# Sliding-window attention before two token-mixing layers: attention by tiles of 128 queries over all heads, in place of head by head

## The chip, the cores and the metric

One program on one core of a Trainium2 chip. The metric is the device time of an execution in microseconds. Before the change three runs took 560.24, 561.93 and 563.65 us; the median is 561.93 us. "TensorE" is PE in the profile (its weight loads are PEld), VectorE is DVE, ScalarE ACT, GpSimd POOL, and SyncE (SP) issues the DMAs.

## The reference

All arrays are fp32. Batch B = 2, H = 8 heads, S = 768 tokens, D = 64, so a token has 512 channels.

```python
scores = (1 / sqrt(D)) * q @ k^T                     # q, k, v: (2, 8, 768, 64)
keep   = (key < n_sink) | (0 <= query - key < window)  # n_sink = 4, window = 128
a = exp(where(keep, scores, -1e9) - rowmax);  a = a / (sum(a) + 1e-9)
x = a @ v                                            # to (2, 768, 512)

h = relu(x @ w_in)                                   # 512 -> 1024; u, v = its two halves
v_n = (v - mean(v)) / sqrt(var(v) + 1e-6)            # over the 512 channels
v_s = w_spatial @ v_n + b_spatial                    # mixes the 768 tokens
y = (u * v_s) @ w_out                                # 512 -> 512

h = relu(y^T @ w_tok1) @ w_tok2                      # tokens 768 -> 256 -> 768
u2 = y + h^T
out = u2 + relu(u2 @ w_ch1) @ w_ch2                  # channels 512 -> 1536 -> 512
```

Both n_sink and window are read on the chip. Values that fit n_sink <= 32 and 1 <= window <= 128 take the path described here; a general path is in the program and isn't executed.

## The kernel before

Every product is made from two parts: an fp32 operand is split into a high part rounded to fp32r and a low part, the rest. `three` (L961 to L965) issues high x high, high x low and low x high; each `pe.matmul` has its own weight load. Writing the high part is one copy on ScalarE (or POOL), the low part one subtraction on VectorE (or POOL).

**Attention** goes by pairs of heads, head by head, and in a head by three groups G of two query tiles of 128 (48 groups). A loop over G, written out on each engine, fixes the order. Per tile `score(G)` multiplies the 64 rows of q of one head with 128, 256 or 288 columns of k: the tile's own block, the block before it and 32 sink columns stored between them (3 matmuls). VectorE adds the mask and takes the minimum in one instruction (L726), ScalarE takes exp with a running row sum (L543), VectorE adds epsilon and inverts (L735, L738), POOL scales the probabilities (L466). Three groups later `turn` transposes them on TensorE (176 transposes, L995, and 64 for the sinks, L1003), ScalarE and VectorE split the result into parts, and two heads later `values` multiplies v (stationary, 128 columns of which the other head's half are zeros) with the transposed probabilities: nine products of three matmuls a head, two of them with the 32 rows of the sinks. The result is x already transposed, channels on the partitions; ScalarE and VectorE split it.

**The dense layers** start after attention, in units, one bank of PSUM each: `v` and `u` (the two halves of w_in), `s` (spatial), `y` (w_out), `t` and `p` (token layer in and out), `h` (first channel layer). Four banks take turns; a unit's bank is free when ScalarE and VectorE have taken its two parts. The order is v0, u0, s0, v1, y0, u1, s1, t0, y1, p0, t1, first h, p1, then the rest. Units `u`, `s`, `p` and `h` have 384 columns, `v`, `y` and `t` 512. `p` needs y as fp32, transposed: VectorE adds y's parts up into v_sb and u_sb (`y_again`, L876), TensorE transposes them (L1132), ScalarE copies, VectorE adds them to the unit's result (L932). The channel layers run in four chunks of 384 tokens: for each of 12 hidden tiles one unit `h` (12 matmuls) and four accumulations into banks 4 to 7 (12 matmuls), one tile behind (`channel_down`). `finish` adds the residual on VectorE (L855, L859) and SyncE stores.

**Weights** come through three stage buffers by DMA; POOL splits each piece (`split_weight`, L475 and L477). The pieces of w_in are split during attention, all others wait for the phase that frees their place: w_spatial and w_out for the last value product, w_tok for the last `u` unit, w_ch1 for the last `y`, w_ch2 for the last `p`.

TensorE's first matmul waits for the masks' parameters, k's high part on VectorE (L766) and its low part on POOL (L485).

## Time and profile before

| | |
|---|---|
| median of three runs | 561.93 us (560.24 to 563.65) |
| span of the profiled execution | 566.9 us, 8134 instructions |
| what the page gives of that execution beside its span | nothing further; the span is 5.0 us above the median |
| first and last matmul | 10.3 us and 561.9 us |
| attention on TensorE | 10.3 to about 162 us |
| TensorE, VectorE, ScalarE, POOL busy | 542.5, 260.2, 178.7, 203.0 us |
| DMA | 27.57 MB, mean 49 GB/s |

A row of groups reads: line, engine, operation, output <- inputs, partitions x elements, count, busy time of the group together in us, mean duration of one in ns, and the engine's idle time just before them with what ended it. Matmuls overlap, and their ends are modelled, so the distance from one start to the next is what a matmul costs in a stream, not its mean duration. A row of the timeline or the chain gives a start, a length and what was merged into it. PEclk is the share of 2.4 GHz that the clock was granted by the records.

### The profile page before, as it was taken

To read this page: it belongs to the slowest core of one execution; us is meant where nothing else is said; L and a number is where in the kernel's file an instruction comes from. 1 tells how busy PE (TensorE), PEld (TensorE's weight loads), DVE (VectorE), ACT (ScalarE), POOL (GpSimd) and SP (SyncE) were. 2 spreads that over 40 slices of the span, in tenths; PEclk is the share of its full clock that TensorE was granted. 3 is DMA by queue.
4 is the path that set the end of the run, shared out by engine and by line. 5 is a ranking of instruction groups with operands and counts; after the bars stand their busy time and mean duration, and the time that the engine had idled before them with its cause. 6 is when DMAs were issued, how large, how long until landed. Compare 5 with 4: busy or idle time off the path is not lost. (4 is left out here: it accounts for less than half of the span.)

```text
span 566.9 us, 8134 instructions
## 1 busy us (share of the span) xinstructions
PE 542.5 (96%) x3096; PEld 506.9 (89%) x3096; DVE 260.2 (46%) x630; ACT 178.7 (32%) x449; POOL 203.0 (36%) x234
## 2 busy tenths in 40 slices
PE   2999999999999999999999995999999999999996
PEld 2788888888878999889998885999999999999996
DVE  6847888887724255322465397611131141113113
ACT  3537677776612411224112341411111111111110
POOL 5835777666619740004800295393000000000000
PEclk9999999999989999999999997999999999999999
DMA  6303321211034030000210041040010010001001
GB/s 211 132 2 108 107 94 46 84 41 48 0 115 122 19 103 1 1 0 2 72 40 1 3 136 56 20 132 17 1 57 0 1 36 20 1 0 57 1 0 57
DMA packets 13578, 27.57 MB, mean 49 GB/s; under 512 B 1632, under 2 KB 5984, under 8 KB 13536
## 3 DMA queue, kind: packets, MB, share of 16 engines
q1 hardware_dynamic: 13536, 27.01, 15.1%
q8 instruction: 26, 0.43, 0.3%
q14 instruction: 16, 0.13, 0.1%
HBM read 23.86 MB, written 3.15 MB: 48 GB/s over the span
## 5 line engine op out<-in xcount | busy, mean ns | idle before, releaser
L963 PE MATMUL bank<-R 128*128 128x384 f32 (+6 forms) x2808 | 515.1, 339 | 12.9 <-POOL R L485 10.3
L963 PEld LDWEIGHTS bank<-R 128*128 128x128 f32 (+2 forms) x2808 | 474.2, 193 | 39.4 <-issue 12.6
L949 DVE SCALAR_TENSOR_TENSOR R<-bank,R 128x384 fp32r<-128x384 f32 (+1 forms) x52 | 29.3, 566 | 158.1 <-ACT R L669 158.1
L669 ACT ACTIVATE R<-bank 128x384 fp32r<-128x384 f32 (+1 forms) x64 | 33.2, 518 | 208.2 <-PE bank L963 208.2
L477 POOL TENSOR_TENSOR R<-stage,R 128x512 fp32r<-128x512 f32 (+1 forms) x42 | 67.3, 1602 | 3.5
L466 POOL TENSOR_SCALAR probs<-probs,rsum 128x288 f32<-128x288 f32 (+1 forms) x96 | 49.2, 525 | 42.7 <-DVE rsum L738 42.7
L475 POOL TENSOR_SCALAR R<-stage 128x512 fp32r<-128x512 f32 (+1 forms) x42 | 33.2, 790 | 68.0 <-PE bank L963 54.8
L543 ACT ACTIVATE probs<-masked,least 128x288 f32<-128x288 f32 (+1 forms) x96 | 47.6, 500 | 1.2 <-DVE least L726 1.2
L726 DVE CUSTOM_DVE_ANT_0 masked<-bank,masks 128x288 f32<-128x288 f32 (+1 forms) x96 | 37.9, 419 | 18.2 <-PE bank L963 17.2
L554 ACT ACTIVATE R<-bank 128x512 fp32r<-128x512 f32 (+1 forms) x48 | 26.9, 561 | 47.9 <-PE bank L995 47.9
L745 DVE TENSOR_TENSOR R<-bank,R 128x512 fp32r<-128x512 f32 (+1 forms) x48 | 30.8, 641 | 13.7 <-ACT R L554 13.7
L995 PE MATMUL bank<-ident,probs 128*128 128x128 f32 x176 | 32.6, 308 | 0.0
L995 PEld LDWEIGHTS bank<-ident,probs 128*128 128x128 f32 x176 | 20.2, 151 | 7.8 <-issue 6.0
L915 DVE TENSOR_TENSOR out_sb<-bank,brow 128x384 f32<-128x384 f32 x16 | 8.9, 554 | 35.6 <-PE bank L963 35.6
L518 POOL TENSOR_TENSOR R<-v_sb,R 128x512 fp32r<-128x512 f32 x12 | 15.1, 1305 | 23.3 <-ACT R L660 23.3
L635 ACT ACTIVATE R<-u_sb 128x384 fp32r<-128x384 f32 x16 | 8.4, 526 | 43.9 <-DVE u_sb L921 43.9
L893 DVE BATCH_NORM_STATS2 stats<-v_sb 128x6 f32<-128x512 f32 x12 | 8.3, 693 | 24.2 <-ACT v_sb L650 19.2
L952 DVE TENSOR_TENSOR R<-bank,R 128x512 fp32r<-128x512 f32 x12 | 8.3, 692 | 23.9 <-ACT R L669 23.9
L543 ACT ACTIVATION_READ_ACCUMULATOR probs<-masked,least 128x1 f32 x96 | 18.4, 192 | 0.0
L735 DVE TENSOR_SCALAR sums_e<-sums 128x2 f32<-128x2 f32 x48 | 18.1, 376 | 0.2 <-ACT probs L543 0.2
L924 DVE TENSOR_TENSOR R<-u_sb,R 128x384 fp32r<-128x384 f32 x16 | 13.0, 811 | 9.5 <-ACT R L635 9.5
L451 POOL TENSOR_TENSOR R<-k_raw,R 128x896 fp32r<-128x896 f32 x7 | 14.6, 2089 | 4.9 <-DVE R L766 4.9
(61 smaller groups left out, 263.1 us busy)
## 6 DMA issues: line engine op xcount, KB each, us to landing
k_raw<-kT SPq DMA_DIRECT2D x8, 448.0 KB, 4.2
q_raw<-qT SPq DMA_DIRECT2D x8, 384.0 KB, 3.5
v_raw<-vL SPq DMA_DIRECT2D x16, 192.0 KB, 2.4
stage<-w_c SPq DMA_DIRECT2D x8, 384.0 KB, 3.1
stage<-w_c SPq DMA_DIRECT2D x12, 256.0 KB, 2.6
outT<-out_sb SPq DMA_DIRECT2D x16, 192.0 KB, 2.0
stage<-w_sp SPq DMA_DIRECT2D x6, 384.0 KB, 4.0
stage<-w_in SPq DMA_DIRECT2D x8, 256.0 KB, 4.4
```

What stands on the lines that cost most here:

```text
L466: pool.tensor_scalar(probs[:, t % NPROB, 0:w], probs[:, t % NPROB, 0:w], rsum[:, t % 12:t % 12 + 1], 1.0, ALU.mult, ALU.mult).then_inc(nor ...
L475: pool.tensor_scalar(hi, raw, 1.0, 1.0, ALU.mult, ALU.mult).then_inc(w_hi_ready, 1)
L477: pool.tensor_tensor(lo, raw, hi, ALU.subtract).then_inc(w_lo_ready, 1)
L543: act.activation(probs[:, t % NPROB, 0:w], masked[:, t % 4, 0:w], ACT.Exp, bias=least[:, t % 12:t % 12 + 1], scale=-1.0, accum_out=sums[:, ...
L554: act.activation(pt_hi[h][:, a:z], tr_bank[G % 2][:, 0:z - a], ACT.Copy)\
L669: act.activation(dst, bank[:, 0:w], f).then_inc(hi_ready, 1)
L726: dve.tensor_tensor_reduce(masked[:, t % 4, 0:w], score_bank[t % 2][:, 0:w], masks[:, m:m + w], 1.0, 3e38, ALU.add, ALU.min, least[:, t % ...
L735: dve.tensor_scalar(sums_e[:, c:c + 2], sums[:, c:c + 2], EPS_SUM, None, ALU.add)\
L745: dve.tensor_tensor(pt_lo[h][:, a:z], tr_bank[G % 2][:, 0:z - a], pt_hi[h][:, a:z], ALU.subtract).then_inc(pt_lo_ready, 1)
L949: ins = dve.scalar_tensor_tensor(out=hl[1][i], in0=bank[:, 0:w], scalar=0.0, in1=hl[0][i], op0=ALU.max, op1=ALU.subtract)
L963: ins = pe.matmul(out, x, y, start=first and m == 0, stop=last and m == 2, skip_group_check=skip)
L995: last = pe.transpose(tr_bank[G % 2][:, at_:at_ + P], probs[:, t % NPROB, c:c + P], ident[:, :])
```

## The change

Attention runs by tiles of 128 queries of one batch, over all eight heads. There are 12 tiles, 96 steps of one head each, and 24 further steps; 8 steps are a window.

- q and k arrive twice, once for partitions 0 to 63 and once for 64 to 127. The stationary operand holds q's high part above and its low part below (`q_st`, VectorE, `q_prepare`), the moving one k's high part twice, then k's low part twice (`k_prepare`, POOL). A score is two matmuls of 128 rows, 288 columns wide (128 for the first tile of a batch). k is kept in two places that alternate, with the sinks between them.
- exp has no running sum, and the probabilities aren't scaled or split. They are transposed two at a time for two heads (176 transposes), copied as fp32 by ScalarE and VectorE in turn. The sink columns of four heads are gathered by ScalarE into one 128 x 128 tile and transposed once (16 transposes).
- Values are fp32 matmuls, the transposed probabilities being stationary, v with a column of ones and one of zeros (66 columns) moving; 176 of them, and 16 of 264 columns for the sinks of four heads. The column of ones yields the row sum. VectorE adds epsilon, inverts and scales (`x_out`).
- x now has tokens on the partitions. It is transposed on TensorE (48 transposes) and split by ScalarE and VectorE.
- The first dense layer (all v and u units, with the layer statistics, the normalising on VectorE, the root and the splitting on POOL) runs in quarters between the heads, from window 2 to window 14, in two banks of its own.
- The dense units go batch by batch side by side: s0, s1, y0, y1, t0, t1, p0, p1, then h. In `p` y isn't rebuilt: its two parts are multiplied as fp32r with the identity into the unit's own bank, so u2 comes out of one accumulation.
- The channel layers run in three chunks of 512 tokens, with three hidden buffers in place of two.
- SBUF is one arena laid out by hand; w_spatial's first half may be split after the last score.
- The second order of loads and the general path are rewritten; the latter isn't executed.

```diff
-TURN_LAG = 3
-VALUE_LAG = 2
-NV = 4
-NPROB = 8
+DV = D + 2
+GV = 4 * DV
+TURN_LAG = 2
+VALUE_LAG = 4
+N_PROB, N_MASKED, N_PT = 8, 4, 3
+CHUNK = 512
+N_CHUNK = B * S // CHUNK
+N_HCH = 3
+def turn_step(m):
+    return 2 * m + 1 + TURN_LAG
+def value_step(m):
+    return 2 * m + 1 + VALUE_LAG
+def x_turn_step(t):
+    return H * t + H - 1 + VALUE_LAG + 2
+WINDOWS = {
+    2: ["v0"], 3: ["v1"], 4: ["v2", "u00"], 5: ["v3", "u01"], 6: ["v4", "u02", "u03"],
+    7: ["v5", "u10"], 8: ["v6", "u11"], 9: ["v7", "u12", "u13"], 10: ["v8", "u20"],
+    11: ["v9", "u21"], 12: ["v10", "u22", "u23"], 13: ["v11", "u30", "u31"], 14: ["u32", "u33"],
+}
+N_STEP = 8 * (max(WINDOWS) + 1)
...
-        for kind, b in ("v0", "u0", "s0", "v1", "y0", "u1", "s1", "t0", "y1", "p0", "t1", "h0", "p1"):
+        units = []
+        for b in range(B):
+            units += [("s", b, c, d) for c in range(2) for d in range(KT)]
+        for b in range(B):
+            units += [("y", b, s) for s in range(NT)]
+        for b in range(B):
+            units += [("t", b, j) for j in range(TOK // P)]
+        for b in range(B):
+            units += [("p", b, c, d) for c in range(2) for d in range(KT)]
+        units += [("h", c, f) for c in range(N_CHUNK) for f in range(NF)]
...
+            def k_prepare(g):
+                t, half = divmod(g, 2)
+                c0 = 0 if t % 2 == 0 else P + SINKS
+                hs = slice(4 * half, 4 * half + 4)
+                raw = k_raw[:, g % 2, :].rearrange("p (h c) -> p h c", c=P)
+                if g >= 2:
+                    pool.wait_ge(s_k[g % 2], 16 * (g // 2 + 1))
+                    if g >= 4:
+                        pool.wait_ge(scored, 4 * (g - 1))
+                    pool.tensor_scalar(k_hi[:, hs, c0:c0 + P], raw, 1.0, 1.0, ALU.mult, ALU.mult).then_inc(k_high_done, 1)
+                pool.wait_ge(k_high_done, g + 1)
+                pool.tensor_tensor(k_lo[:, hs, c0:c0 + P], raw, k_hi[:, hs, c0:c0 + P], ALU.subtract).then_inc(k_ready, 1)
...
-            def normalise(G):
-                g, k = G // 3, G % 3
-                pool.wait_ge(rsum_ready, G + 1)
-                for i in (2 * k, 2 * k + 1):
-                    t = NT * g + i
-                    w = window_of(i)[1]
-                    pool.tensor_scalar(probs[:, t % NPROB, 0:w], probs[:, t % NPROB, 0:w], rsum[:, t % 12:t % 12 + 1],
-                                       1.0, ALU.mult, ALU.mult).then_inc(normed, 1)
+            def root(t):
+                pool.wait_ge(rstd_in, t + 1)
+                pool.tensor_tensor(rstd[:, t % 2:t % 2 + 1], rstd[:, t % 2:t % 2 + 1], pw, ALU.pow).then_inc(rstd_out, 1)
+            def split_vn(t):
+                b, i = divmod(t, NT)
+                pool.wait_ge(normed, t + 1)
+                pool.tensor_scalar(vn_hi[b][:, i, :], v_sb[:, t % 2, :], 1.0, 1.0, ALU.mult, ALU.mult).then_inc(vn_high_done, 1)
+                pool.wait_ge(vn_high_done, t + 1)
+                pool.tensor_tensor(vn_lo[b][:, i, :], v_sb[:, t % 2, :], vn_hi[b][:, i, :], ALU.subtract).then_inc(vn_ready, 1)
...
+            def q_prepare(g):
+                raw = q_raw[:, g % 2, :]
+                dve.wait_ge(s_q[g % 2], 16 * (g // 2 + 1))
+                if g >= 2:
+                    dve.wait_ge(scored, 4 * (g - 1))
+                dve.tensor_scalar(q_st[:, g % 2, :], raw, -float(D) ** -0.5, None, ALU.mult).then_inc(q_high_done, 1)
+                dve.wait_ge(q_high_done, g + 1)
+                dve.scalar_tensor_tensor(out=q_st[D:P, g % 2, :], in0=raw[D:P, :], scalar=-float(D) ** -0.5,
+                                         in1=q_st[D:P, g % 2, :], op0=ALU.mult, op1=ALU.subtract).then_inc(q_ready, 1)
...
+            def x_out(g):
+                t, half = divmod(g, 2)
+                got = x_bank[half][:, 0:GV].rearrange("p (h c) -> p h c", c=DV)
+                se, rs = sums_e[:, 4 * half:4 * half + 4], rsum[:, 4 * half:4 * half + 4]
+                dve.wait_ge(valued, 2 * g + 2)
+                dve.tensor_scalar(se.unsqueeze(2), got[:, :, D:D + 1], EPS_SUM, None, ALU.add).then_inc(sums_done, 1)
+                dve.wait_ge(sums_done, g + 1)
+                dve.reciprocal(rs, se).then_inc(rsum_done, 1)
+                dve.wait_ge(rsum_done, g + 1)
+                if t >= 2:
+                    dve.wait_ge(turned, turn_index[("x", t - 2)] + 1)
+                dve.tensor_tensor(x_nat[:, t % 2, 256 * half:256 * half + 256].rearrange("p (h c) -> p h c", c=D),
+                                  got[:, :, 0:D], rs.unsqueeze(2).to_broadcast([P, 4, D]), ALU.mult).then_inc(x_nat_ready, 1)
+            def x_low(t):
+                part, i = divmod(t, 3)
+                dve.wait_ge(x_hi_ready, t + 1)
+                dve.tensor_tensor(x_lo[part % 2][:, :, P * i:P * i + P],
+                                  tr_bank[turn_index[("x", t)] % 2][:, :].rearrange("p (k c) -> p k c", c=P),
+                                  x_hi[part % 2][:, :, P * i:P * i + P], ALU.subtract).then_inc(x_lo_ready, 1)
...
-                    three(score_bank[t % 2][:, 0:w], (q_hi[a][row, own], q_lo[a][row, own]),
-                          (k_hi[a][row, c:c + w], k_lo[a][row, c:c + w]), True, True).then_inc(scored, 1)
+                q = q_st[:, g % 2, P * (n % 4):P * (n % 4) + P]
+                pe.matmul(score_bank[n % 2][:, 0:w], q, k_hi[:, h, 0:w], start=True, stop=False)
+                pe.matmul(score_bank[n % 2][:, 0:w], q, k_lo[:, h, 0:w], start=False, stop=True).then_inc(scored, 1)
...
-                for at_, (bank, c0, width, sinks, j, pc) in list(enumerate(products))[part * k:part * k + part]:
-                    first = h == 0 and bank not in [p_[0] for p_ in products[:at_]]
-                    if first and bank == 1 and n:
-                        pe.wait_ge(x_lo_ready, 2 * n - 1)
-                    if sinks and not any(p_[3] for p_ in products[:at_]):
-                        pe.wait_ge(ps_lo_ready, g + 1)
-                    dst = (xa_banks[n % 2], xb_bank)[bank][:, c0:c0 + width]
-                    rows = slice(0, SINKS if sinks else P)
-                    hi, lo = (ps_hi, ps_lo) if sinks else (pt_hi, pt_lo)
-                    last = three(dst, (v_hi[g % NV][rows, j, :], v_lo[g % NV][rows, j, :]),
-                                 (hi[h][rows, pc:pc + width], lo[h][rows, pc:pc + width]), first, False, True)
...
+            def turn_sinks(g):
+                n = turn_index[("sink", g)]
+                wait_turn_bank(n)
+                pe.wait_ge(gathered, sink_n[g] + 1)
+                pe.transpose(tr_bank[n % 2][:, 0:P], p_cat[:, :], ident[:, :]).then_inc(turned, 1)
+            def turn_x(t):
+                n = turn_index[("x", t)]
+                wait_turn_bank(n)
+                pe.wait_ge(x_nat_ready, 2 * (t + 1))
+                pe.wait_ge(x_settled, 16 * (t + 1))
+                for k in range(KT):
+                    ins = pe.transpose(tr_bank[n % 2][:, P * k:P * k + P], x_nat[:, t % 2, P * k:P * k + P], ident[:, :])
+                ins.then_inc(turned, 1)
+            def values(m):
...
+                at_ = 0
+                for head in (2 * m, 2 * m + 1):
+                    h, place = head % H, head % 4
+                    for _, slot in blocks(t):
+                        ins = pe.matmul(bank[:, DV * place:DV * place + DV], p_t[:, m % N_PT, at_:at_ + P],
+                                        v_sl[:, slot, DV * h:DV * h + DV], start=m % 2 == 0 and at_ == 0, stop=False,
+                                        skip_group_check=True)
+                        at_ += P
+                if ("sink", g) in turn_index and m % 2:
+                    if g % 2 == 0 and t % NT == 2:
+                        pe.wait_ge(s_vs, 16 * (t // NT + 1))
+                    pe.wait_ge(pt_sink, sink_n[g] + 1)
+                    ins = pe.matmul(bank[:, 0:GV], p_ts[:, sink_n[g] % 2, :], vs_sl[:, GV * (g % 2):GV * (g % 2) + GV],
+                                    start=False, stop=True, skip_group_check=True)
+                ins.then_inc(valued, 1)
...
+            for n in range(N_STEP):
...
+                count = quanta_by(n) - (quanta_by(n - 1) if n else 0)
+                if n < N_HEAD:
+                    score(n)
+                for _ in range((count + 1) // 2):
+                    next(quarters)
+                for m in range(N_PAIR):
+                    if turn_step(m) == n:
+                        turn_pair(m)
+                        if ("sink", m // 2) in turn_index and m % 2:
+                            turn_sinks(m // 2)
+                for _ in range(count // 2):
+                    next(quarters)
+                for m in range(N_PAIR):
+                    if value_step(m) == n:
+                        values(m)
+                for t in range(TILES):
+                    if x_turn_step(t) == n:
+                        turn_x(t)
...
-                    pe.wait_ge(y_f_ready, NT * (b + 1))
-                    for m in range(HALF // P):
-                        ins = pe.transpose(banks[NW + n % NW][:, P * m:P * m + P],
-                                           y_f[b][:, HALF // P * u[3] + m, P * u[2]:P * u[2] + P], ident[:, :])
-                    ins.then_inc(y_turned, 1)
+                    for m in range(NT // 2):
+                        s = NT // 2 * c + m
+                        pe.matmul(out[:, P * m:P * m + P], y_hi[b][:, s, own], identr[:, :], start=m == 0, stop=False,
+                                  skip_group_check=True)
+                        pe.matmul(out[:, P * m:P * m + P], y_lo[b][:, s, own], identr[:, :], start=False, stop=False,
+                                  skip_group_check=True)
...
+                    own, cols = slice(P * f, P * f + P), slice(CHUNK * c, CHUNK * c + CHUNK)
+                    for k in range(KT):
+                        ins = three(out[:, :], wc1_hi[:, k, own], wc1_lo[:, k, own], up_hi[:, k, cols], up_lo[:, k, cols],
+                                    k == 0, k == KT - 1)
...
+        x = x.reshape(B, H, NT, P, D).transpose(0, 2, 4, 1, 3).reshape(TILES, D, H * P)
+        return np.concatenate([x, x], axis=1)
...
+    v_one = np.concatenate([v, ones, nothing], axis=3)
+    sink_k = k[:, :, 0:SINKS, :].transpose(0, 3, 1, 2).reshape(B, D, H * SINKS)
+    sink_v = np.zeros((B, 4, SINKS, 2, 4, DV), np.float32)
+    for h in range(H):
+        sink_v[:, h % 4, :, h // 4, h % 4, :] = v_one[:, h, 0:SINKS, :]
```

## Rows read from the trace of the kernel before

**Rows 1.** the page: busy us, share of the span, instructions.

```profile
PE 542.5 (96%) x3096; PEld 506.9 (89%) x3096; DVE 260.2 (46%) x630; ACT 178.7 (32%) x449; POOL 203.0 (36%) x234
```

**Rows 2.** stages: busy time and instructions of each engine, PEclk, DMA share, GB/s.

```profile
0.00:10.30 10.30, 0.00 (x0) 0.00 (x0) 6.94 (x21) 2.65 (x3) 5.27 (x17) 1.00 0.65 216
10.30:44.00 33.70, 33.19 (x129) 28.57 (x129) 20.38 (x71) 17.22 (x53) 20.31 (x28) 1.00 0.24 79
44.00:162.00 118.00, 117.71 (x832) 102.94 (x831) 94.59 (x310) 80.81 (x240) 75.82 (x109) 1.00 0.19 64
163.00:562.00 399.00, 391.56 (x2136) 375.38 (x2136) 135.18 (x224) 77.42 (x152) 101.57 (x82) 0.99 0.12 36
```

**Rows 3.** end chain; timeline of TensorE: start us, us, what.

```profile
366.04 195.81 PE bank L963 x1128
...
222.72 31.48 PE L963 MATMUL bank<-R 128*128 128x512 f32 x138
```

**Rows 4.** timeline of TensorE's weight loads near 154 us.

```profile
153.79 0.46 PEld L995 LDWEIGHTS bank<-ident,probs 128*128 128x128 f32 x4
...
154.22 0.25 PEld L1003 LDWEIGHTS bank<-ident,probs 128*128 128x128 f32 x2
...
154.44 1.45 PEld L963 LDWEIGHTS bank<-R 128*128 128x128 f32 x9
```

**Rows 5.** timeline of TensorE, transposes early and late in attention.

```profile
19.93 1.12 PE L995 MATMUL bank<-ident,probs 128*128 128x128 f32 x4
20.84 0.63 PE L1003 MATMUL bank<-ident,probs 128*128 128x128 f32 x2
...
150.44 0.66 PE L995 MATMUL bank<-ident,probs 128*128 128x128 f32 x4
...
150.93 0.38 PE L1003 MATMUL bank<-ident,probs 128*128 128x128 f32 x2
```

**Rows 6.** TensorE groups, 44 to 162 us: xcount | busy, mean ns.

```profile
L963 PE MATMUL bank<-R 64*128 64x288 f32 x156 | 27.6, 309 | 0.0
...
L963 PE MATMUL bank<-R 32*128 32x256 f32 x90 | 18.5, 310 | 0.0
```

**Rows 7.** timeline of TensorE and stage sums around its longest wait.

```profile
349.46 0.88 PE L1132 MATMUL bank<-ident,u_sb 128*128 128x128 f32 x3 [6.46 <-DVE R L949]
...
340.00:366.00 26.00, 18.82 (x100) 17.68 (x99) 19.30 (x25) 8.94 (x19) 10.01 (x8) 0.87 0.10 31
```

**Rows 8.** ScalarE and POOL, groups by shape, whole span.

```profile
L543 ACT ACTIVATE probs<-masked,least 128x288 f32<-128x288 f32 x64 | 33.3, 524 | 0.5 <-DVE least L726 0.5
...
L477 POOL TENSOR_TENSOR R<-stage,R 128x512 fp32r<-128x512 f32 x24 | 31.6, 1317 | 2.0
...
L475 POOL TENSOR_SCALAR R<-stage 128x512 fp32r<-128x512 f32 x24 | 15.4, 643 | 15.7 <-PE bank L963 15.7
```

**Rows 9.** VectorE, groups by shape, whole span (columns as in rows 6).

```profile
L726 DVE CUSTOM_DVE_ANT_0 masked<-bank,masks 128x288 f32<-128x288 f32 x64 | 27.2, 454 | 13.4 <-PE bank L963 13.3
...
L735 DVE TENSOR_SCALAR sums_e<-sums 128x2 f32<-128x2 f32 x48 | 18.1, 376 | 0.2 <-ACT probs L543 0.2
...
L906 DVE TENSOR_SCALAR v_sb<-v_sb,mv,rstd 128x512 f32<-128x512 f32 x12 | 5.7, 542 | 1.5 <-POOL rstd L515 1.5
...
L713 DVE SCALAR_TENSOR_TENSOR R<-q_raw,R 128x768 fp32r<-128x768 f32 x8 | 8.6, 1076 | 0.0
L893 DVE BATCH_NORM_STATS2 stats<-v_sb 128x6 f32<-128x512 f32 x12 | 8.3, 693 | 24.2 <-ACT v_sb L650 19.2 <-issue 5.0
...
L738 DVE RECIPROCAL rsum<-sums_e 128x2 f32<-128x2 f32 x48 | 7.9, 165 | 1.6
...
L726 DVE DVE_READ_ACCUMULATOR2_ANT least<- 128x1 f32 x96 | 7.8, 81 | 0.0
...
L758 DVE TENSOR_TENSOR R<-bank,R 128x512 fp32r<-128x512 f32 x8 | 5.5, 682 | 0.1
...
L755 DVE TENSOR_TENSOR R<-bank,R 128x256 fp32r<-128x256 f32 x8 | 3.3, 416 | 3.7 <-ACT R L565 3.7
```

1660 lines of the change are left out of this document (741 added, 919 removed).

## The prediction, made before the changed kernel was built

> **What bounds the kernel now.** I read the busy line first, then the stages, then the spacing of TensorE's instructions inside a stage. TensorE is busy for 96% of the span, no other engine for half of it [rows 1]. By stages [rows 2] there is a start of 10.3 us without a matmul, attention from 10.3 to 163 us, and the dense layers from 163 us to the end. In both TensorE has an instruction running nearly always, so its spacing from start to start is what counts. In the dense layers it follows the columns: 1128 matmuls of 384 columns follow each other in 195.81 us, 173.6 ns each, and 138 of 512 columns in 31.48 us, 228 ns each [rows 3]. Both lie on 13 ns + 0.42 ns a column, which gives 133 ns for 288 columns. Narrow ones don't follow this: six fp32 weight loads for transposes start within 0.65 us, 108 ns each [rows 4], and a 128-column matmul can't outrun its load. So: 512 columns 228 ns, 384 columns 174, 288 columns 133, 128 columns 108.
>
> Attention has two losses on top. First, the page records no lower clock before 44 us (PEclk 1.00), but only 129 matmuls run in the 33.7 us from 10.3, against 832 in the 118 us after: 261 ns against 142 ns [rows 2]. Four transposes need 0.91 us at 19.93 and 0.49 us at 150.44 [rows 5]; a factor near two is the lower level, 1.2 GHz against 2.4. At 142 ns the 129 would have taken 18.3 us, so the slow start costs 15.4 us. Second, a 64-row score matmul of 288 columns has 27.6/156 = 177 ns of busy time after 44 us against the 133 of its columns, a 32-row one of 256 columns 18.5/90 = 206 ns against 121 [rows 6]. I read this as a loss where the number of rows changes (128 to 64 to 128, 32 for the sinks). A last loss lies in the dense layers: 6.46 us of waiting for a VectorE result at 349 us, with the clock at a mean of 0.87 over the 26 us around it [rows 7].
>
> **The dense layers after attention.** Spatial (16 units of 18 x 384), second layer (12 x 12 x 512) and token layer in (4 x 18 x 512) keep their work: 288 x 0.1736 + 144 x 0.228 + 72 x 0.228 = 50.0 + 32.8 + 16.4 = 99.2 us. Token layer out: its 96 matmuls of 384 stay (16.7 us); its 48 transposes (5.2 us) become 96 fp32r matmuls of 128 columns against the identity (10.4 us): 27.1 us. Channel chunks of 512: 1152 matmuls of 384 (200.0 us) become 864 of 512 (197.0 us), a gain of only 3.0 us, since the columns are the same and just 288 fixed parts of 13 ns go. Sum 323.3 us. The same list before, without the first layer, gives 99.2 + 21.9 + 200.0 = 321.1 us. The first layer, 144 x 0.228 + 192 x 0.1736 = 32.8 + 33.3 = 66.1 us, leaves this stage, and so does the wait at 349 us: y is no longer added up on VectorE into u_sb for transposing, and both batches' y, t, p units alternate so that each unit waits for something two or more units old. The wait and the slow clock behind it cost 6.5 + (26 x 0.13) = 9.9 us, all of which I count as gained. What could be late in its place is POOL's splitting of weights: a 512-column piece is 1.32 + 0.64 = 1.96 us [rows 8], and the twelve of the first channel layer (23.5 us) lie beside t and p (43 us), so it is hidden; without that cover it would cost up to 23 us.
>
> The end: the last matmul ends at 561.85 us [rows 3], 5.0 us before the span's end; the last additions grow from 384 columns to 512, 0.55 to 0.69 us (0.416 at 256 columns, 0.682 at 512 [rows 9]), with five in a row on the path: 6 us with the store.
>
> **The attention stage with the first layer in it: TensorE.** Scores: stacking hi over lo in 128 rows makes three matmuls two: 160 x 0.133 + 32 x 0.108 = 24.8 us, with no change of row groups. Transposes: 176 of probabilities, 16 of gathered sinks (64 before), 48 of x (new) = 240 x 0.108 = 25.9 us. The first layer: 66.1 us. Values: 432 fp32r matmuls go; 176 fp32 matmuls of 66 columns and 16 of 264 columns come. The trace has no fp32 matmul that isn't a transpose, so this is bounded. Lower end: like the fp32 transposes, which load the same 128 x 128, 0.108 us [rows 4]. Upper end: four passes each with its own load, 0.432 us. I take the geometric mean, 0.216 us (twice the nearest row): 38.0 us, and 0.4 us for the wide ones (ends 0.12 and 0.5): 6.4 us. TensorE sum 24.8 + 25.9 + 66.1 + 44.4 = 161.2 us.
>
> What the Trainium skill says here stands by itself. Its page FP8 and Floating Point Precision (TensorE Precision Notes) says that true fp32 goes through the array in four passes, and Perfetto Trace Analysis (Engine Utilization) halves the output rate for a low-and-high fp32 pass. No row here shows either; if each pass loads its weights anew, the values cost 76 us, the rival of the dear fp32 matmul below.
>
> **The same stage: other engines.** A window of 8 steps has one tile of 8 heads. VectorE [rows 9]: masks 8 x (0.454 + 0.081) = 4.3; two copies of transposes, between 0.54 and 0.69, 1.2; sums, reciprocal (0.17) and scaling from PSUM, 2 x (0.376 + 0.17 + 0.416) = 1.9; low half of x 0.69; q twice (0.54 + 0.72, the latter 1.076 x 512/768) = 2.5; layer statistics and normalising 0.69 + 0.33 + 0.54 = 1.6. Together 12.2 us. TensorE per window: 16 scores 2.1, 22 transposes 2.4, values 4.3, v 2.7, one u 2.1 = 13.6 us, with two u 15.7. So TensorE leads by 10%, no more, once the dense work has begun. ScalarE has 8 x 0.524 and some eight copies near 0.5, 8.5 us; POOL two splits of k (3.9), one of v (2.0), 5.9 us [rows 8] and a small root, and 9.8 in the first four windows, where it also splits w_in. Neither leads. DMA: k and q come doubled, 48 x 256 KB, and v 3.2 MB: 16 MB in 150 us, 107 GB/s where the first 10.3 us moved 216 [rows 2], behind a ring of two; nothing on the path waits for it.
>
> The loops are in a fixed order, so a step in which VectorE is heavy (x_low, which waits for ScalarE's x_high, then q_prepare, then statistics: 3.5 us before the next mask) can hold a score up behind its two banks. I charge 0.8 us a window, 10 us in all (ends 0 and 40).
>
> Slow start: without dense work in windows 0 and 1 TensorE needs 8.8 us a window at the full level and 17.6 at the half, which is 10.3 + 1 + 35 = 46 us, near the 44 us at which the rate doubled before. I leave the loss as it was, 16 us (ends 0 and 18). What the Trainium skill has on it: TensorE: Matmul & The Clock Gate (Part 4) says that transposes don't count as activity for the clock. The 0.49 us for four in [rows 5] only shows them running at the full level among matmuls. If it holds, the start with its thin scores stays slow at least until the first layer joins at step 16, which is the value taken.
>
> Before the first score, q's two operations now come ahead of the masks on VectorE: 1 us later. Between the stages the spatial weights wait for the last score and are split in 6 x 1.55 us beside windows 13 and 14 (11 us): 3 us lost.
>
> **Sum.** 10.3 + 1 + 161.2 + 10 + 16 + 3 = 201.5 us to the end of the stage (before 163.05, without the first layer). + 323.3 + 6 = 530.8 us against the span of 566.9. The profiled span was 5.0 us over the median of the three runs (561.93; the page gives no other time for this execution), so I take off the same: 526 us, 6.4% less. Of the 36 us, 28 are attention's (152.7 us for itself before, now 201.5 - 10.3 - 66.1 = 125.1), and 8 the dense layers' (the wait and its clock, less 2 us of token layer out and 1 at the end).
>
> **Rivals.** (1) Dear fp32 matmuls: four passes with a load each. For it: it is the literal meaning of full precision. Against: transposes of the same fp32 data cost one load. It adds 176 x 0.216 = 38.0 us and 16 x 0.1 = 1.6: 565.6 us, slower than before. The point from which it decides is (561.9 - 526)/176 = 0.20 us more, 0.42 us a matmul. If a pass took the 0.206 us of the 32-row matmul [rows 6], a matmul would be 0.82 us and the time 632 us. Chance 0.18 (0.15 slower, 0.03 same). (2) VectorE becomes the bound: fp32 matmuls as cheap as transposes (19 us less), so windows are set by 12.2 us of VectorE. At the 80% that it kept up between 44 and 162 us (94.6 of 118 [rows 2]) its 146 us need 182, which is no gain over my sum; at 95% they need 154, and 10.3 + 1 + 154 + 11 for windows 13 and 14 + 3 + 4 of slow start + 329.3 - 5 = 508 us. Chance 0.17. (3) The order holds TensorE up: a step takes 2.1 us by way of mask, exp, transposes and values, where my sum has (161.2 + 10 + 16 - 11)/96 = 1.8; 10.3 + 1 + 202 + 11 + 3 = 227 us to the stage's end: 552 us. For it: ScalarE and VectorE alternate on every tile. Against: lags of two steps each (3.4 us) over some 1.3 us of work. Chance 0.12. (4) Channel chunks don't gain: 3 us more, inside the forecast.
>
> **Numbers.** Forecast 526 us, chance 0.5, rivals 0.18, 0.17, 0.12, and 0.03 for anything else. Range 505 to 562: below it the VectorE-bound case at its best, above it rival 1 at its full price. 0.5% (2.8 us) is about what can be told from no change. Faster 0.77 (nearly all of the forecast and of rivals 2 and 3), same 0.06 (the upper ends of these, and 0.03 of rival 1), slower 0.17 (the rest of rival 1, and 0.02 of the unnamed).
>
> **What would show it.** The rate of the channel stage: 864 matmuls in 197 us. The spacing of the fp32 value matmuls, 0.11, 0.22 or 0.43 us, decides most. The end of the first layer near 201 us; VectorE below 85% in windows 4 to 11; no gap above 3 us after it; four transposes in 0.9 us at the start and 0.5 us later. The forecast is wrong if the fp32 spacing exceeds 0.42 us, or if TensorE's idle or stretched time in the stage is above 40 us.

## The result, and the profile after

The changed kernel takes 547.23 us (median of 4 runs, 545.71 to 548.6), the kernel before beside it 561.77 us (560.24 to 563.65): a ratio of 0.971 (the two medians alone give 0.974), with a 95% interval of 0.965 to 0.976. It is faster, by 2.9%. The forecast was 526 us, so less than half of the gain came. The profiled execution took 545.71 us for a span of 543.9.

The page of the kernel after, busy line (as [rows 1]); the last two lines are the busy tenths of TensorE and VectorE in 40 slices:

```profile
span 543.9 us, 7218 instructions
PE 509.3 (94%) x2712; PEld 445.5 (82%) x2712; DVE 227.7 (42%) x559; ACT 132.4 (24%) x279; POOL 183.4 (34%) x204
...
PE   1888899999999997999999999999999999999995
...
DVE  6677776687667422755322133111123111321114
```

TensorE has 384 matmuls fewer than before (2712 against 3096), and as many weight loads, and is still busy for 94% of the span. This line looks like that of a kernel bound by TensorE, and it misled me: a busy TensorE instruction can be one that is stretched, and the short waits are 6% of the span. The stages say more (kernel after, columns as in [rows 2]): start, windows 0 and 1, windows 2 to 10, the last windows, all dense layers, and nearly the whole of the channel layers.

```profile
0.00:6.50 6.50, 0.00 (x0) 0.03 (x1) 2.10 (x3) 2.41 (x3) 2.28 (x9) 1.00 0.64 191
6.50:33.20 26.70, 18.16 (x88) 16.72 (x88) 19.90 (x72) 7.80 (x20) 20.07 (x21) 1.00 0.60 203
33.20:166.30 133.10, 123.48 (x844) 111.64 (x844) 97.27 (x296) 60.72 (x143) 62.83 (x68) 1.00 0.30 93
166.30:206.70 40.40, 36.17 (x221) 33.04 (x222) 17.02 (x50) 14.15 (x32) 20.58 (x27) 0.99 0.17 49
206.70:538.20 331.50, 331.46 (x1560) 284.06 (x1560) 88.33 (x135) 47.36 (x84) 77.61 (x82) 0.99 0.12 36
339.00:537.00 198.00, 198.00 (x858) 161.00 (x857) 35.77 (x55) 21.50 (x36) 22.08 (x24) 1.00 0.07 23
```

Attention and the first layer end at 206.7 us (forecast 201.5), the dense layers take 331.5 us (forecast 323.3), and 5.7 us follow them (forecast 6). In windows 2 to 10 TensorE lacks 9.6 us of being busy and VectorE works 73% of the time. The waits of TensorE in the kernel after (us in total, times, longest):

```profile
PE bank L894 <- DVE small L714: 16.0, 14, 3.9
PE bank L894 <- DVE q_st L705: 6.5, 1, 6.5
PE bank L879 <- POOL wsp_lo L508: 3.2, 1, 3.2
```

The wait of 6.46 us for y [rows 7] is gone. The largest is now that of a score for the mask before it (L714), which frees its bank. The timeline of the kernel after at the end of one window shows how it comes about (start us, us, instruction, in brackets the idle time before it and what ended it):

```profile
86.82 0.65 PE L934 MATMUL bank<-ident,x_nat 128*128 128x128 f32 x4
...
87.44 0.30 PE L895 MATMUL bank<-k_lo,q_st 128*128 128x288 f32 x1
...
87.51 0.60 ACT L590 ACTIVATE x_hi<-bank 128x512 fp32r<-128x512 f32 x1 [0.88 <-PE bank L934]
...
88.14 0.69 DVE L741 TENSOR_TENSOR x_lo<-bank,x_hi 128x512 fp32r<-128x512 f32 x1 [1.38 <-ACT x_hi L590]
...
88.75 0.42 DVE L703 TENSOR_SCALAR q_st<-q_raw 128x512 fp32r<-128x512 f32 x1
...
89.20 0.69 DVE L705 SCALAR_TENSOR_TENSOR q_st<-q_raw,q_st 64x512 fp32r<-64x512 f32 x1
...
89.92 0.69 DVE L749 BATCH_NORM_STATS2 small<-v_sb 128x6 f32<-128x512 f32 x1
...
90.98 0.46 DVE L714 CUSTOM_DVE_ANT_0 masked<-bank,masks 128x288 f32<-128x288 f32 x1
...
91.59 0.30 PE L894 MATMUL bank<-k_hi,q_st 128*128 128x128 f32 x1 [0.77 <-DVE small L714]
```

The score of L895 at 87.44 is finished at 87.74, but its mask comes at 90.98, and the next score but one needs its bank. VectorE first stands idle for 1.38 us for ScalarE's high part of x, then does the low part, two operations for q and the statistics, 2.84 us. This is the heavy stretch that the prediction names (3.5 us before the next mask); it priced it at 0.8 us a window. Here the values fill most of the delay, and 0.77 us of idle time are left. Of the 16.0 us of such waits 6.4 lie in windows 0 and 1, and 2.2 at their end; the others are single waits of 0.7 to 1.4 us.

### The profile page after: what moved, and what is told of

The parts are those of the page before. It is cut to its first block, busy times and chain, and to the rows that moved or that the text cites. A ratio compares the mean times of both kernels' runs of the same rounds, so it can differ in the third digit from the quotient of the medians.

```text
span 543.9 us, 7218 instructions
## 1 busy us (share of the span) xinstructions
PE 509.3 (94%) x2712; PEld 445.5 (82%) x2712; DVE 227.7 (42%) x559; ACT 132.4 (24%) x279; POOL 183.4 (34%) x204
## 4 chain that ended last, share of the span: by engine, by line
PE 81%; DVE 7%; issue 5%; POOL 3%; ACT 2%; DMA 1%; DVEq 0%; SPq 0%; ACTq 0%; POOLq 0%
PE bank L879 22%; PE bank L881 22%; PE bank L880 22%; PE bank L952 5%; PE bank L918 2%; PE bank L894 2%; DVE masked L714 2%; PE bank L895 2%; ACT x_hi L590 1%; DVE q_st L703 1%; PE bank L934 1%; POOL wsp_lo L508 1%; DVE q_st L705 1%; PE bank L1112 1%; DVE small L749 1%
## 5 line engine op out<-in xcount | busy, mean ns | idle before, releaser
L559 ACT ACTIVATE probs<-masked,small 128x288 f32<-128x288 f32 (+1 forms) x96 | 47.4, 510 | 90.0 <-DVE small L714 87.5
L879 PE MATMUL bank<-up_hi,wc_hi 128*128 128x512 f32 x144 | 57.0, 396 | 0.0
L880 PE MATMUL bank<-up_lo,wc_hi 128*128 128x512 f32 x144 | 56.9, 395 | 0.0
L881 PE MATMUL bank<-up_hi,wc_lo 128*128 128x512 f32 x144 | 56.8, 394 | 0.0
L879 PE MATMUL bank<-hch_hi,wc_hi 128*128 128x512 f32 x144 | 56.7, 394 | 0.0
L881 PE MATMUL bank<-hch_hi,wc_lo 128*128 128x512 f32 x144 | 56.6, 393 | 0.0
L894 PE MATMUL bank<-k_hi,q_st 128*128 128x288 f32 (+1 forms) x96 | 35.0, 367 | 22.5 <-DVE small L714 16.0
L880 PE MATMUL bank<-hch_lo,wc_hi 128*128 128x512 f32 x144 | 56.0, 389 | 0.0
L714 DVE CUSTOM_DVE_ANT_0 masked<-bank,masks 128x288 f32<-128x288 f32 (+1 forms) x96 | 39.5, 426 | 22.5 <-PE bank L895 19.0
L952 PE MATMUL bank<-v_sl,p_t 128*128 128x66 f32 x352 | 47.2, 277 | 0.0
L952 PEld LDWEIGHTS bank<-v_sl,p_t 128*128 128x128 f32 x352 | 46.1, 200 | 0.3
L880 PEld LDWEIGHTS bank<-hch_lo,wc_hi 128*128 128x128 f32 x144 | 27.1, 188 | 6.2
```

Source lines behind the costliest of these rows:

```text
L559: act.activation(probs[:, n % N_PROB, 0:w], masked[:, n % N_MASKED, 0:w], ACT.Exp, bias=least[:, n % 8:n % 8 + 1], scale=-1.0).then_inc(ex ...
L714: dve.tensor_tensor_reduce(masked[:, n % N_MASKED, 0:w], score_bank[n % 2][:, 0:w], masks[:, m:m + w], 1.0, 3e38, ALU.add, ALU.min, least[ ...
L879: pe.matmul(out, a_hi, b_hi, start=first, stop=False, skip_group_check=skip)
L880: pe.matmul(out, a_hi, b_lo, start=False, stop=False, skip_group_check=skip)
L881: return pe.matmul(out, a_lo, b_hi, start=False, stop=last, skip_group_check=skip)
L894: pe.matmul(score_bank[n % 2][:, 0:w], q, k_hi[:, h, 0:w], start=True, stop=False)
```

## Experiments

All times are medians; the kernel before ran beside each. Its own runs spread from 560 to 570 us and their median moves between 560.6 and 566.3 us from one session to the next, while a version of the changed kernel spreads over 3 us only. So changed kernels are compared among themselves, in microseconds. In a diff, `[...]` stands for an index that is left out.

**The kernel before once more**, unchanged.

> The kernel before, unchanged, looked at again. Theory A (my forecast took the wrong base): the changed kernel's execution took 545.71 us for a span of 543.9, 1.8 us more than its span. If the same 1.8 us lie around every span, the profiled execution of before (span 566.9) took some 568.7 us, 7 us over the median of 561.8, because its slow start was long. Then this look shows a span near 560 us and TensorE's rate doubles earlier than 44 us, some 14 us earlier (near 30 us). Theory B: profiling always adds some 5 us to before. Then the span is near 566.9 again and the rate doubles near 44 us again. Time by either: ratio 1.00 within 0.5%.

566.21 us (560.15 to 569.19), ratio 1.002 [0.995, 1.008]; its profiled execution took 566.04 us for a span of 564.2. So the time is the span and some 1.8 us, here as in the kernel after. The profiled execution of before (span 566.9) thus lay near 568.7 us, among the slowest of its kernel. The rate of TensorE doubled at 38.3 us in the repeated one, not near 30 or near 44.

**The changed kernel once more**, unchanged.

> The changed kernel, unchanged. Both theories: ratio to before 0.97, time 545.5 to 549. Its four runs fell into two pairs (545.7, 545.9 and 548.5, 548.6). Theory A says that the pairs differ by how long the clock stays low (at the start, where it rose 28 us into the span, or after the gap of 3.6 us ahead of the spatial layer), so a look at the longer kind shows a later rise. A rival: the 512-column matmuls differ between executions (232 ns here against 228 before); then the channel layers' 200 us change instead.

546.69 us (545.97 to 547.8), ratio 0.974 [0.967, 0.981]. In this profile the rate rises at 28.8 us (28.3 in the first), windows 0 and 1 take 27.6 us (26.7), and the channel layers as long as before. That speaks against the rival, a changed spacing of the 512-column matmuls, and isn't enough to show the theory, since the execution was none of the longer kind.

**Channel chunks of 384 in the changed kernel:**

```diff
-CHUNK = 512
+CHUNK = 384
```

> The changed kernel with the channel layers in four chunks of 384 tokens (undoes that part alone): 1152 matmuls of 384 columns in place of 864 of 512. By the prediction's rows (174 and 228 ns) it is 3 us slower. By the spacing measured in the changed kernel (231.8 ns for 512, 175 for 384) 1152 x 0.175 = 201.6 against 200.3 us, and the last additions are 1 us shorter: no difference beyond 0.5 us. If the long 512 spacing is the place of the operands and not their width, the 384 ones show more than 175 ns too.

547.16 us (546.3 to 549.22), against 546.69 of the same session: no difference that can be told. The channel layers take 201.1 us with 384, and 199.6 with 512; the end behind the last matmul is 0.9 us shorter.

**The low part of x behind the next mask**, which is the test of the VectorE order:

```diff
                 for t in range(TILES):
-                    if x_turn_step(t) == n:
+                    if x_turn_step(t) == n - 1:
                         x_low(t)
```

The operation then stands one step later in VectorE's written order, behind the masks of the next step.

> The changed kernel with one instruction moved: VectorE takes x's low half (x_low) one step later, behind the next score's mask, so it no longer waits for ScalarE's x_high ahead of that mask. The windows 2 to 10 exceed TensorE's own work by 1.5 to 3.4 us each, 18 us together, of which 0.6 to 2.5 us are one gap behind x's transposes. Theory: these gaps are VectorE's order; 0.7 to 1.2 us a window go, 7 to 12 us in all, 536 to 541 us. Rival: VectorE has too much work in a window (11 to 13.6 us of 13 to 17), so the wait comes back at the next step and the gain is under 3 us.

530.1 us (528.31 to 531.48), ratio 0.944 [0.937, 0.951]: 16.6 us, from one instruction's place. Windows 2 to 10 and TensorE's longest wait of this kernel:

```profile
31.50:154.80 123.30, 121.50 (x846) 112.31 (x845) 94.83 (x299) 62.00 (x143) 63.48 (x71) 1.00 0.33 103
```

```profile
PE bank L894 <- DVE small L714: 8.5, 6, 4.9
```

The same matmuls need 123.3 us instead of 133.1, TensorE is busy for 98.5% of them, and the waits on masks fall from 16.0 to 8.5 us; 7.4 of these 8.5 lie in windows 0 and 1. The rest of the gain is 1.6 us in windows 0 and 1, 1.8 in the last windows and 2.9 in the dense layers, where this run has no low clock behind the hand-over: its gap there is 2.6 us, and the clock didn't fall.

**The identity matmuls of token layer out alone, in the kernel before.** The `y_again` of VectorE, its transposes and the addition go; two matmuls against the identity take their place:

```diff
+ pe.matmul(out[:, P*m:P*m+P], y_hl[b][i][...], identr[:, :], start=m == 0 and i == 0, stop=False)
...
- pe.transpose(banks[NW + n % NW][...], y_f[b][...], ident[:, :])
- y_again(b)
```

> The kernel before with one part of the change alone: in the token layer out y's two parts are multiplied with the identity into the unit's own bank (96 matmuls of 128 columns in place of 48 transposes), and y is no longer added up on VectorE. The prediction: the wait of 6.46 us and the slow clock behind it (some 3.4 us) go, 5.2 us of matmuls come: 4.7 us faster, 555.9 us beside the 560.5 level. Rival: something else is late at the same place (t's low part on VectorE, or the splitting of w_tok2), so the wait stays in part and it is no faster, or 5 us slower.

563.48 us (556.2 to 565.79), ratio 0.991 [0.984, 0.999]. The place where TensorE had waited 6.46 us, in this kernel:

```profile
325.00:352.00 27.00, 27.00 (x165) 25.56 (x164) 7.51 (x13) 6.12 (x12) 14.07 (x11) 1.00 0.27 82
```

No idle time and no low clock. Fastest run against fastest (556.2 and 560.2) it is 4.0 us, medians 2.8. Two profiled executions in which the rate rose at the same time agree: this one (38.5 us) has a span of 558.7, the repeated one of before (38.3 us) 564.2; 5.5 us, of which 1.7 are a lower clock at the end of attention that this run doesn't have.

**The first layer with high x high alone in the changed kernel**, two thirds of its matmuls left out (44 us of TensorE's work; the output lacks the two cross products):

```diff
- ins = three(out[:, :], x_hi[...], x_lo[...], win_hi[...], win_lo[...], k == 0, k == KT - 1)
+ ins = pe.matmul(out[:, :], x_hi[part % 2][:, k, own], win_hi[:, k, FH:FF], start=k == 0, stop=k == KT - 1)
```

> The changed kernel with the first dense layer computed from one product of the three (high x high alone; the others are left out), its units still between the heads: 2/3 of 66.1 us, 44 us less TensorE work in windows 2 to 14, everything else the same. If TensorE alone bounds the stage: 44 us less, 503 us. Theory: the windows had TensorE work of 10.9 to 15.4 us against 11 to 13.6 us of VectorE, so VectorE soon takes over at some 12 us a window: windows 2 to 10 lose 10 to 18 us, the last three 12 us: 517 to 525 us. Rival, order: with less filling, each wait in the fixed order shows more, and the gain is below 20 us.

548.98 us (547.71 to 549.38), ratio 0.971 [0.962, 0.980]: nothing gained with 44 us of work less. Windows 2 to 10 of it, and its longest waits:

```profile
36.70:171.30 134.60, 110.87 (x699) 97.74 (x699) 97.33 (x296) 60.63 (x143) 61.96 (x68) 0.89 0.28 92
```

```profile
PE bank L894 <- DVE small L714: 28.3, 22, 6.8
PE bank L879 <- POOL wsp_lo L508: 10.1, 1, 10.1
```

The windows take 134.6 us, as with all matmuls; the freed time turned into waits and into a granted clock of 0.89. The lower clock is a part of that: 0.89 over 134.6 us is 14.8 us of TensorE's clock lost, so this run alone doesn't part the waits from the clock. Together with the run that moved x_low (the same matmuls, 9.8 us less in these windows) the reading is this: TensorE did not set the pace of the changed kernel, nor did VectorE's load (97.3 of 134.6 us); its order did.

**The pieces of w_spatial split earlier**, one a step from step 97:

```diff
- if n >= N_HEAD + 8 and n % 2 == 0 and EARLY + (n - N_HEAD - 8) // 2 < EARLY + NT:
-     split_weight(EARLY + (n - N_HEAD - 8) // 2)
+ if N_HEAD + 1 <= n < N_HEAD + 1 + NT:
+     split_weight(EARLY + n - N_HEAD - 1)
```

> The changed kernel with POOL splitting the first half of w_spatial in steps 97 to 102, one piece a step, in place of steps 104 to 114, every second. Theory: the gap of 3.6 us ahead of the spatial layer and the 6.8 us at the lower clock behind it (3.4 us lost) go: 6 to 7 us, 540 us. Rival: POOL then normalises v later, and the last units of the first layer wait for it instead: under 2 us.

542.62 us (541.03 to 543.48), ratio 0.960 [0.950, 0.969]: 4 us, where 6 to 7 were expected. In the kernel after the hand-over looked so, chain of waits and then TensorE's timeline:

```profile
205.46 1.00 POOL wsp_lo L508
206.46 0.24 issue
206.70 0.66 PE bank L879
```

```profile
206.70 0.66 PE L879 MATMUL bank<-wsp_hi,vn_hi 128*128 128x384 f32 x1 [3.23 <-POOL wsp_lo L508]
...
211.96 0.52 PE L880 MATMUL bank<-wsp_lo,vn_hi 128*128 128x384 f32 x1
212.28 0.48 PE L881 MATMUL bank<-wsp_hi,vn_lo 128*128 128x384 f32 x1
212.60 0.34 PE L879 MATMUL bank<-wsp_hi,vn_hi 128*128 128x384 f32 x1
212.77 0.34 PE L880 MATMUL bank<-wsp_lo,vn_hi 128*128 128x384 f32 x1
```

A wait of 3.2 us, and behind it matmuls 0.32 us apart until 212.60, 0.17 after it: 18 of them in 5.9 us where 3.1 would do. The gap costs nearly its own length again. With the earlier splits both are gone; the wait at this place is 0.9 us, for ScalarE's u_sb. The last windows are 2.3 us shorter and the dense layers 2.8; in the profiled execution windows 0 to 10 are 3 us longer, as its clock rose at 21.8 us and fell twice again before 39 us.

**Both of these, and the masks ahead of q at the start:**

```diff
-            q_prepare(0)
             build_masks()
+            q_prepare(0)
```

(SyncE likewise loads the masks' inputs ahead of q and k.)

> Three edits together: x_low one step later, w_spatial split earlier, and at the start the mask parameters loaded and the masks built before q is prepared. After x_low alone (530.1 us) the clock no longer falls ahead of the spatial layer; its gap is 3.2 us. Theory: the gap of 3 us goes, and the first masks come 1 to 2 us earlier: 525 to 527 us. Rival: the start is bound by the low clock and not by the masks: 1 us at most there, 527 to 529.

526.75 us (526.0 to 526.9), ratio 0.933 [0.924, 0.941]. The two single gains make 20.7 us and the three together 19.9, but the single gains can't be added: both hold the same 2.8 us of the dense layers, the low clock behind the hand-over. Against the kernel with x_low alone moved, the profile says what the other two bring: windows 0 and 1 are 4.5 us shorter and the first score is 2.3 us later, so some 2.2 us are the third edit's, and 1.5 us in the last windows for the earlier splits. That the result is the 526 us of the forecast is chance; its sum had other errors in it (below).

**The first layer with high x high alone again, on that kernel** (same edit as above; cross products left out, so its output is not that of the reference).

> The first dense layer from one product of the three again (the other two left out, 44 us of TensorE work), now on top of the three edits that gave 526.75 us. Theory: without the wait for x_high ahead of the mask the stage is bound by TensorE and can follow its work until VectorE (12 us a window) sets it: the windows 2 to 10 go from 123 us to some 108, the last three from 37 to 25: 500 us, if the clock stays up. Rival: the fixed order itself is the bound, as with the same cut before (549 us against 547, and the clock fell seven times): 520 us or more.

506.4 us (506.32 to 507.46), ratio 0.902 [0.898, 0.907]: of 44 us, 20.3 show now.

```profile
29.90:141.70 111.80, 97.70 (x702) 87.73 (x701) 95.50 (x296) 60.78 (x142) 63.52 (x70) 0.98 0.34 111
```

With the order mended TensorE's work does set a part of the time. Less than half of what was left out shows; VectorE is now busy for 95.5 of 111.8 us (85%) and may hold the rest, but no run shows that.

**The high part of q on ScalarE**, on the kernel with all three edits:

```diff
- dve.tensor_scalar(q_st[:, g % 2, :], raw, -float(D) ** -0.5, None, ALU.mult).then_inc(q_high_done, 1)
+ act.activation(q_st[:, g % 2, :], q_raw[:, g % 2, :], ACT.Copy, scale=-float(D) ** -0.5).then_inc(q_high_done, 1)
```

> The three edits, and q's high part made by ScalarE (24% busy) in place of VectorE: 24 x 0.5 us less on VectorE, 24 x 0.6 more on ScalarE. Theory, TensorE bound now: the windows exceed TensorE's own work by 0.4 to 1.8 us, 9 us together, so at most 3 us go, 524 to 526.5 us. Rival, VectorE bound: 1 us a window, 12 us.

523.37 us (522.78 to 523.63), ratio 0.932 [0.926, 0.936]: 3.4 us, a little more than the theory's 3 and far from the rival's 12. The profile has 2.0 of them in windows 2 to 10.

**Filling matmuls at the start**, to raise the clock sooner, on the kernel with all three edits (30 before the first score, 3 a step for 16 steps):

```diff
+ fill(30)
...
+ if n < 2 * H:
+     fill(3)
```

> The three edits, and filling matmuls of the identity with itself on TensorE: 30 ahead of the first score (from some 2 us on) and 3 in each of the first 16 steps; nobody reads their result. Windows 0 and 1 now take 20.6 us for 10 us of TensorE work at the full level, the rate doubling at 26 us. Theory: TensorE's low level costs 6 to 8 us there and activity ends it: the rate doubles before 15 us and the time is 519 to 522 us. Rival: these windows wait for masks and exps, not for TensorE: the fillings (48 x 0.1 us) cost as much as they give, 525 to 528.

533.79 us (531.76 to 534.23), 7 us slower. The windows of this kernel before the first score and after it:

```profile
2.00:8.50 6.50, 6.50 (x30) 6.35 (x30) 5.43 (x25) 1.27 (x3) 1.89 (x2) 1.00 0.80 262
...
8.60:37.60 29.00, 28.09 (x136) 27.93 (x136) 14.69 (x50) 9.55 (x21) 17.74 (x19) 1.00 0.53 179
```

TensorE is busy from 2 us on with 0.9 us of breaks behind the first score, and matmuls still start 0.2 us apart and more until 36.8 us, against 26.1 us without the fillings. Both the theory and the rival were wrong: this early work didn't raise the clock sooner, and windows 0 and 1 took 8.5 us more, not the 48 x 0.1 us of the rival: at the lower level a filling takes 0.2 us (30 in 6.50 us).

**The same in the kernel before** (34 matmuls of 128 columns ahead of its first score).

> The kernel before with 34 such filling matmuls ahead of its first score. Theory A (the executions of before lie at 560 and at 566 to 569 us because the rate doubles at different times, 38.3 and 44.2 us in the two profiled ones of 566.0 and some 568.7): with the clock up at the start the two levels become one, and below: 15 us less than the longest, 550 to 554 us. Rival: it falls again as soon as the scores with their waits begin, since activity in the first groups is what decides: 558 to 568, two levels as before.

565.98 us (560.41 to 569.27), ratio 1.008 [1.002, 1.013]. The spread stays. In its profile the fillings keep TensorE busy from 1.9 to 9.4 us, and the rate rises at 29.0 us. So the spread isn't made by a lack of early matmuls.

**Four operands moved in SBUF by 32 fp32 columns (128 bytes)**, on the kernel with q on ScalarE:

```diff
-A_WSP = 0
-A_WC1 = 0
+A_WSP = 32
+A_WC1 = 32
```

(w_out and w_tok1 lie behind w_spatial and move with it.)

> The version of 523.37 us (three edits and q's high part on ScalarE) with w_spatial, w_out, w_tok1 and w_ch1 32 columns further on in SBUF. Why: 512-column matmuls start 232 ns apart in the changed kernel and 227 to 228 in the one before, whatever other engines do, and the spacing depends on which operands are read; in the kernel before all operands lie at multiples of 512 columns, in the changed one the first region does and the others are 32 columns off. Theory, relative place: the channel-up, spatial and second-layer matmuls then start 227 to 228 ns apart (174 for 384 columns), 2 to 3 us less, 520.5 to 521.5 us, the channel layers 198 us instead of 199.6. Rival: w_in and x, both in the shifted regions, show 232 to 235 too, so relative place is not it: no change.

518.1 us (517.85 to 518.27), ratio 0.919 [0.913, 0.925]: 5.3 us less than before the edit, all of it in the dense layers (328.7 and 322.8 us), and the fastest version of those that compute the whole, 29 us under the changed kernel. One product of the second channel layer in the kernel after, then in this one:

```profile
458.25 0.39 PE L879 MATMUL bank<-up_hi,wc_hi 128*128 128x512 f32 x1
458.48 0.39 PE L880 MATMUL bank<-up_lo,wc_hi 128*128 128x512 f32 x1
458.70 0.39 PE L881 MATMUL bank<-up_hi,wc_lo 128*128 128x512 f32 x1
458.94 0.40 PE L879 MATMUL bank<-up_hi,wc_hi 128*128 128x512 f32 x1
```

```profile
442.15 0.39 PE L885 MATMUL bank<-up_hi,wc_hi 128*128 128x512 f32 x1
442.38 0.39 PE L886 MATMUL bank<-up_lo,wc_hi 128*128 128x512 f32 x1
442.61 0.39 PE L887 MATMUL bank<-up_hi,wc_lo 128*128 128x512 f32 x1
442.83 0.39 PE L885 MATMUL bank<-up_hi,wc_hi 128*128 128x512 f32 x1
```

Three matmuls start within 0.69 us in the one and within 0.68 in the other; over the whole channel layers it is 199.6 us against 195.65, so 231 and 226.5 ns a matmul. The kernel just before this edit has the spacings of the kernel after, so the edit made the difference. The gain is about twice what was expected, and why is open: of the three products of hch with w_ch2, neither of which moved, two went from 231 to 227 ns as well, while those of w_in and x in the first stage stay at 232.

**The kernel before, one more profile**, to see what parts its fast executions from its slow ones.

> The kernel before once more, one look. Theory A: the time follows the moment at which TensorE's rate doubles at the start, half a microsecond for each microsecond: 44.2 us gave a span of 566.9, 38.3 us 564.2. A look at the shorter kind (span 558.4) shows some 27 us. Theory B: the two kinds differ somewhere else, and the moment is 38 us or later at a span of 558.

562.52 us, span 560.7. Attention's instructions in one stretch of 3 us, in the kernel before as first profiled, then in this run of it:

```profile
29.00:32.00 3.00, 3.00 (x14) 2.72 (x13) 1.18 (x6) 0.39 (x2) 0.37 (x2) 1.00 0.03 5
...
44.00:47.00 3.00, 3.00 (x21) 2.52 (x21) 2.30 (x8) 1.17 (x4) 2.61 (x3) 1.00 0.45 123
```

```profile
29.00:32.00 3.00, 3.00 (x20) 2.63 (x19) 1.43 (x7) 1.17 (x4) 0.70 (x2) 1.00 0.02 5
...
44.00:47.00 3.00, 3.00 (x23) 2.73 (x23) 2.57 (x10) 2.34 (x10) 1.87 (x3) 1.00 0.23 68
```

TensorE's rate goes up at 29.9 us here and at 44.2 there, with the same instructions ahead of it. Four profiled executions (this one, the one with fillings, the repeated one and the first) have the rise at 29.9, 29.0, 38.3 and 44.2 us and spans of 560.7, 558.6, 564.2 and 566.9: the later the rise, the longer. The moment is not all of it, for the first two differ by 2.1 us of span and 0.9 us of rise. Taken apart at the first matmul of the dense layers, the part before lasts 156.8, 156.5, 160.3 and 163.1 us and follows the rise, 0.4 us for each microsecond. From there to the end of the wait for y it is 187.7, 184.8, 186.4 and 186.4 us: here the clock fell once more at the end of attention in three of them (granted clock from 155 to 175 us 0.83, 1.00, 0.91 and 0.91). So the spread of the kernel before is a rise at different moments and a fall that comes or not. The span of 558.4 us that the expectation speaks of was not profiled.

## Why the prediction was wrong, by its own steps

The direction was right, and the time lies inside the range. The size was not. The steps that failed are the charge for the order of the instructions on VectorE (10 us for the stage; windows 2 to 10 alone were 18.1 us over TensorE's work) and the base from which a span became a time (8.1 us); the dense layers were 8.2 us too low, and a better start and TensorE's work gave 7.0 us back. In all, 21.2 us of the forecast gain are missing, 13.1 in the span and 8.1 in how I turned a span into a time.

**The base: wrong by 8.1 us.** I took 5.0 us off the span because the span of before was that much above its median. By the repeated runs a time is the span and 1.8 us, and the profiled execution of before was some 7 us above its median, since its clock rose late. So I had to add 1.8 us and took 5.0 off, which is 6.8 us; 1.3 more come because the profiled run of after lies 1.5 us below its median. A forecast built on one profiled execution inherits what its clock did: I had the slow start at 16 us from a run in which it ended at 44 us, though the changed kernel's rate rises at 28 us.

**TensorE's work in the stage: right.** Forecast 161.2 us; counted with the spacings of back-to-back matmuls in the trace (0.232 us for 512 columns, 0.175 for 384, 0.133 for 288, 0.108 for 128, 0.105 for a half of a value matmul) it is 159.0. The step on which I thought most hung, the fp32 value matmul, was taken at 0.216 us between 0.108 and 0.432; that it came out so close is luck, as it was a geometric mean of two bounds. Groups of the kernel after (columns as in [rows 6]) and the timeline of the two kinds:

```profile
L952 PE MATMUL bank<-v_sl,p_t 128*128 128x66 f32 x352 | 47.2, 277 | 0.0
...
L960 PE MATMUL bank<-vs_sl,p_ts 128*128 128x264 f32 x32 | 10.6, 413 | 0.0
```

```profile
89.33 1.00 PE L952 MATMUL bank<-v_sl,p_t 128*128 128x66 f32 x8
...
90.17 0.66 PE L960 MATMUL bank<-vs_sl,p_ts 128*128 128x264 f32 x2
```

There are 352 instructions for 176 matmuls of the code, and eight of them take 90.17 - 89.33 = 0.84 us, 0.105 us each and 0.21 us a matmul. So a true fp32 matmul is two loads and two instructions here, and each takes what a load of the stationary took in [rows 4], 0.108 us, more than the 0.041 us of 66 columns by the line of the prediction. Rival 1, four loads, is out. What the Trainium skill says in FP8 and Floating Point Precision (TensorE Precision Notes), four passes, would be 0.43 us if each had a load of its own; the trace has two instructions for each. The two of a matmul with 264 columns start 0.277 us apart, 2.2 times the 0.124 us of that line, which fits the low-and-high pass at half the output rate of its Perfetto Trace Analysis (Engine Utilization). Two instructions at half the rate could also be the four passes; the trace doesn't part the two.

**The lead of TensorE, and the 0.8 us a window: this step failed.** I wrote that TensorE leads by 10% and charged 10 us for the order. Windows 2 to 10 hold 115.0 us of TensorE's own work in 133.1 us, 18.1 us over, where nine times 0.8 makes 7.2. Of these, 9.6 us are idle time of TensorE. Placing one VectorE operation behind the next mask took 9.8 us out of these windows and 16.6 us out of the whole, and taking 44 us from TensorE gave nothing. The other 8.3 us are still there with the order mended, 6.5 of them spread over the spacings of TensorE; what makes them is not shown. By the sign that I had set, idle or stretched time above 40 us, the forecast was wrong too: 206.7 - 6.5 - 159.0 = 41.2 us. VectorE was busy for 97.3 us in these nine windows, 10.8 each (forecast 12.2), so rival 2 played no part. Rival 3, the order, is what happened, though it cost less than I had priced it: its bound of 2.1 us a step holds for the few steps at a window's end and not for all. The queue behind the waiting x_low was in my text; I didn't follow it to the score that needs its bank.

**Windows 0 and 1: right by luck.** Forecast 16 us of loss, measured 16.8, of which part is VectorE: the first score runs at 6.5 us, and those after the first two wait until 11.53 for masks that stand behind q. The working behind the number was wrong: I had 8.8 us of TensorE work a window, and these two hold 9.8 together; and the clock didn't wait for the first layer, whose first matmul starts at 33.9 us, but rose at 28.3. The start itself was 4.8 us better than forecast, since the first score no longer waits for the masks' parameters.

**The hand-over: too low.** Forecast 3 us for the wait for w_spatial and nothing for the clock behind it. The wait is 3.2 us, the clock behind it another 2.8 (in the dense layers' sum), and the last windows are 6.3 us over TensorE's work where I had this wait and 3 more.

**The dense layers: 8.2 us too low.** 2.8 us are the slow matmuls after the gap. 1080 matmuls of 512 columns ran at 232 ns, not at the 228 of [rows 3]: 4.1 us. The rest, 1.3 us, is spread over the small units. The list of the work was right: token layer out took 27.6 us (forecast 27.1), the channel layers 199.6 (197.0), and the chunks gave what was said of rival 4, nothing that can be told. The wait and slow clock at 349 us were real and went: I counted 9.9 us for them and 5.2 for the dearer identity matmuls, a gain of 4.7 together, and that part alone gave 4.0.

In one sum from 526: 8.1 for the base, 5.2 for attention with the first layer (206.7 against 201.5), 8.2 for the dense layers, less 0.3 at the end, is 547.2 us.

What stays open: why the clock of one program rises at different moments, what the 8.3 us are that windows 2 to 10 still take beyond TensorE's work, what about the place of an operand makes a matmul 2% slower, and what the move of the first layer between the heads is worth by itself; it was not tried alone.

## What to carry to other kernels

Where one engine must serve a short chain (score, mask, exp) and long side work in a written-out order, look at each place where it waits for a third engine's result before the chain's next operation: here one low part, moved behind one mask, was worth 16.6 us, more than the whole change had brought. The test for which engine bounds a stage is to leave out work of the supposed bound; a busy share of 94% didn't tell. That test needs the granted clock beside it, since work left out can lower the clock, as it did here. Gains of single edits add up only where their stages differ: two of them here held the same 2.8 us. Before a span becomes the base of a sum, find at which moment of it the clock rose.
